# Second MLP's down projection with tokens as the moving side, and an output that is turned before it is stored

**Profiler page.** How to read it: one execution, slowest core, us unless ns; L and a number is a source line. 1 busy time by engine, 2 the same in 40 slices (tenths; PEclk the granted TensorE clock), 3 DMA queues, 4 the chain that set the end, 5 groups by cost and what they waited for, 6 DMA issues and landing times.

```text
span 926.5 us, 16870 instructions
## 1 busy us (share of the span) xinstructions
PE 920.1 (99%) x6197; PEld 852.9 (92%) x6197; DVE 630.5 (68%) x1314; ACT 462.9 (50%) x914; POOL 187.0 (20%) x270
## 2 busy tenths in 40 slices
PE   8999999999999999999999999999999999999998
PEld 6999988888888888888999999999999999999998
DVE  7698787576676667556667375757676758564757
ACT  7787667665676567434344244515253334334232
POOL 4344343333323225246322000000000000000000
DMA  9999689875998739736853586766887676866663
GB/s 207 253 255 354 177 230 289 226 221 189 263 251 267 215 108 268 266 138 215 316 206 103 207 333 245 261 239 250 302 312 248 245 263 244 325 245 250 229 249 136
DMA packets 175073, 222.36 MB, mean 240 GB/s; under 512 B 108688, under 2 KB 129680, under 8 KB 172688
## 3 DMA queue, kind: packets, MB, share of 16 engines
q1 hardware_dynamic: 158048, 170.42, 57.0%
q0 software_dynamic: 15200, 50.34, 16.7%
q10 hardware_dynamic: 1744, 0.52, 0.3%
HBM read 178.78 MB, written 42.47 MB: 239 GB/s over the span
## 4 chain that ended last, share of the span: by engine, by line
PE 98%; DVE 1%; DMA 0%; issue 0%; ACTq 0%; DVEq 0%
PE ps L748 17%; PE ps L750 16%; PE ps L749 16%; PE ps L889 14%; PE ps L887 14%; PE ps L888 14%; PE ps L740 2%; PE ps L703 2%; PE ps L716 2%; DMA k_nat<-in_k 0%; DVE probs_b L1227 0%; DVE q_t L1265 0%; PE ps L677 0%; PE ps L678 0%; DVE row_inv L1254 0%
## 5 line engine op out<-in xcount | busy, mean ns | idle before, releaser
L748 PE MATMUL ps<-x_hi,gv_hi 128*128 128x512 f32 (+2 forms) x488 | 178.7, 366 | 0.8 <-DVE neg_max L1227 0.8
L750 PE MATMUL ps<-x_hi,gv_lo 128*128 128x512 f32 (+2 forms) x488 | 178.0, 365 | 0.0
L749 PE MATMUL ps<-x_lo,gv_hi 128*128 128x512 f32 (+2 forms) x488 | 177.9, 365 | 0.0
L887 PE MATMUL ps<-xc,wc 128*128 128x384 f32 x504 | 170.2, 338 | 0.0
L888 PE MATMUL ps<-xc,wc 128*128 128x384 f32 x504 | 170.2, 338 | 0.0
L889 PE MATMUL ps<-xc,wc 128*128 128x384 f32 x504 | 170.2, 338 | 0.0
L1413 DVE TENSOR_TENSOR tt<-ps,tt 128x384 f32<-128x384 f32 x108 | 59.1, 556 | 83.5 <-PE ps L889 83.1
L889 PE MATMUL ps<-wc,hc_lo 128*128 128x256 f32 x378 | 106.9, 283 | 0.0
L887 PE MATMUL ps<-wc,hc_hi 128*128 128x256 f32 x378 | 106.9, 283 | 0.0
L888 PE MATMUL ps<-wc,hc_hi 128*128 128x256 f32 x378 | 106.9, 283 | 0.0
L251 POOL DMA_DIRECT2D w_raw<-in_moe_w_gate x60 | 45.7, 762 | 300.7 <-DVE wo_lo L1304 295.0
(11 more groups left out here) (116 smaller groups left out, 1673.0 us busy)
## 6 DMA issues: line engine op xcount, KB each, us to landing
wc<-wprep SPq DMA_DIRECT2D x54, 1024.0 KB, 6.9
wc<-wprep SPq DMA_DIRECT2D x54, 768.0 KB, 5.7
wprep<-p_out SPq DMA_DIRECT2D x18, 1792.0 KB, 7.0
w_raw<-in_moe_w_gate POOLq DMA_DIRECT2D x60, 256.0 KB, 4.1
w_raw<-in_moe_w_val POOLq DMA_DIRECT2D x60, 256.0 KB, 5.0
w_raw<-in_moe_w_out POOLq DMA_DIRECT2D x60, 256.0 KB, 5.2
v_nat<-in_v SPq DMA_DIRECT2D x40, 128.0 KB, 6.3
xr<-x_dram SPq DMA_DIRECT2D x3, 1536.0 KB, 10.2
```

Source lines behind the costliest of these rows:

```text
L748: pe.matmul(dst, w_h, m_h, start=first, stop=False)
L749: pe.matmul(dst, w_h, m_l, start=False, stop=False)
L750: return pe.matmul(dst, w_l, m_h, start=False, stop=last)
L887: pe.matmul(dst, s_h, m_h, start=opens, stop=False, skip_group_check=True)
```

**Old kernel.**

| | us |
|---|---|
| median of 3 runs | 929.03 (928.52 to 929.91) |
| profiled execution | 928.4 |
| its span | 926.5 |
| TensorE busy | 920.1 (99%) |
| VectorE busy | 630.5 (68%) |
| ScalarE busy | 462.9 (50%) |
| GpSimd busy | 187.0 (20%) |

**Reference program.**

```python
x = windowed_attention(q, k, v)            # 2304 tokens x 512
x = (sigmoid(x @ w_gate) * (x @ w_val)) @ w_out     # first MLP, 512 -> 1536 -> 512
a, b = x @ w_a, x @ w_b                    # second MLP, "up" pairs of the kernel
out = ((a * b) @ w_out).astype(np.float32) # "down" pairs of the kernel; out is [2304, 512]
```

**Patch.** Down pairs now use the form of the up pairs: weights are stationary and 384 tokens move. The accumulator `acc_t` therefore holds output columns on partitions and tokens along the free axis. VectorE transposes it in place, in blocks of 32x32: the whole of it, in four instructions, behind the last down pair of the first two supers, and block by block between the adds of the last pair. A 32x32 transpose leaves pieces of 32 output columns (128 bytes) of one token together, so the stores move 128-byte pieces: 16 issues for a super, from SyncE's queue after a weight load in the first pair of the next super; the last super's go out on the queues of SyncE and ScalarE.

```diff
-            for s in range(SUPERS - 1):
-                ...
-                pool.dma_start(out[s * SUPER:(s + 1) * SUPER, :].rearrange("(i p) n -> p i n", p=P),
-                               acc[:, :, :]).then_inc(out_stored, 16)
+        def store_out(eng, s):
+            for t in range(KT):
+                eng.wait_ge(out_turned, KT * s + t + 1)
+                for a in range(0, P, BLOCK):
+                    eng.dma_start(
+                        out[s * SUPER:(s + 1) * SUPER, t * P + a:t * P + a + BLOCK].rearrange("(n c) d -> c n d", c=BLOCK),
+                        acc_t[a:a + BLOCK, t, :].rearrange("c (n d) -> c n d", d=BLOCK)).then_inc(out_stored, 16)
+        def store_last(eng, i, j, u, parts):
+            eng.wait_ge(last_turned, 2 * LAST_TURNS.index((i, j)) + u + 1)
+            at, t = (SUPERS - 1) * SUPER + j * BW, 2 * i + u
+            for a in parts:
+                rows = slice(a * BLOCK, (a + 1) * BLOCK)
+                eng.dma_start(
+                    out[at:at + BW, t * P + a * BLOCK:t * P + (a + 1) * BLOCK].rearrange("(n c) d -> c n d", c=BLOCK),
+                    acc_of(ALL_PAIRS - 1, i, j, u)[rows, :].rearrange("c (n d) -> c n d", d=BLOCK)).then_inc(
+                        last_stored, 16)
...
             for n in range(4, 2 * ALL_PAIRS):
                 load_wc(n)
                 if n == 2 * PAIRS2 + 3:
                     load_xr(2)
+                if n % (2 * PAIRS2) == 3 and n > 3:
+                    store_out(sp, n // (2 * PAIRS2) - 1)
...
+            for i, j in LAST_TURNS:
+                store_last(sp, i, j, 0, range(4))
+            store_last(sp, 1, 0, 1, range(2))
+            # ScalarE's queue:
+            for i, j in LAST_TURNS:
+                store_last(act, i, j, 1, range(4) if (i, j) != LAST_TURNS[-1] else range(2, 4))
...
-                    for tile in UNIT_TILES[u]:
-                        rows = slice(tile * P, (tile + 1) * P)
-                        for t in range(2):
-                            w_h, w_l = (wc[:, slot, :, i, at + t * P:at + (t + 1) * P] for i in range(2))
-                            to = (tile - UNIT_TILES[u][0]) * HALF_DM
-                            mm = three(bank(b, to, to + HALF_DM), hc_hi[:, t, k, rows], hc_lo[:, t, k, rows], w_h, w_l,
-                                       opens and tile == UNIT_TILES[u][0] and t == 0, t == 1)
+                for t in range(2):
+                    w_h, w_l = (wc[:, slot, u, i, at + t * P:at + (t + 1) * P] for i in range(2))
+                    if kind_of(g)[0] == "up":
                         m_h, m_l = (xc[:, x_at, i, t * BW:(t + 1) * BW] for i in range(2))
+                    else:
+                        m_h, m_l = hc_hi[:, t, k, :], hc_lo[:, t, k, :]
+                    mm = three(full(b), w_h, w_l, m_h, m_l, opens and t == 0, t == 1)
...
+            def turn_last(i, j, u):
+                dve.wait_ge(((c11, c12), (c21, c22))[i][j][u], ALL_PAIRS)
+                a = acc_of(ALL_PAIRS - 1, i, j, u)
+                dve.transpose(a, a).then_inc(last_turned, 1)
...
                 if more and q == 8:
                     x_lo_of(s + 1, 6)
+                    for made in (c11, c22, c12, c21):
+                        for u in range(2):
+                            dve.wait_ge(made[u], g + 1)
+                    for t in range(KT):
+                        dve.transpose(acc_t[:, t, :], acc_t[:, t, :]).then_inc(out_turned, 1)
```

More of the change, by code:

```diff
@@ L69 @@
 TILES = BW // P
-UNIT_TILES = (range(0, 2), range(2, TILES))
+OUT_IN = 4 * KT * 16
+LAST_TURNS = [(0, 0), (1, 1), (0, 1), (1, 0)]
 XC_SLOTS, WC_SLOTS = 13, 3
@@ L180, in attention_mlp_program @@
         hc_raw = place("hc_raw", A_HC_LO, [P, 2, K, BW])
-        acc = place("acc", A_ACC, [P, 2 * TILES, DM])
+        acc_t = place("acc_t", A_ACC, [P, KT, SUPER])
         tt = place("tt", A_TT, [P, 7, BW])
@@ L224, in attention_mlp_program @@
         hc_hi_ready, hc_lo_ready = sem("hc_hi_ready"), sem("hc_lo_ready")
-        out_stored, last_stored = sem("out_stored"), sem("last_stored")
+        out_turned, out_stored = sem("out_turned"), sem("out_stored")
+        last_turned, last_stored = sem("last_turned"), sem("last_stored")
         mlp1 = (moe_w_gate, moe_w_val, moe_w_out)
@@ L303, in full @@
             return ps[:, i, 0:BW]
[L305 to L310, removed]
         def result(g, u, i):
-            if kind_of(g)[0] == "up":
-                return full(i)
-            return by_tile(bank(i, 0, len(UNIT_TILES[u]) * HALF_DM))
+            return full(i)
         def ch(g, u):
@@ L327, in held_at @@
         def held_at(g, u, i):
-            if kind_of(g)[0] == "up":
-                return tt[:, 2 * i + u, :]
-            return by_tile(tt[:, 2 * i:2 * i + 2, :].rearrange("p u n -> p (u n)")[:, unit_columns(u)])
+            return tt[:, 2 * i + u, :]
         def t11(g, u):
@@ L342, in attention_mlp_program, with acc_of @@
         c21_up = tt[:, 6, :]
-        def acc_of(i, j, u):
-            tiles = UNIT_TILES[u]
-            return acc[:, j * TILES + tiles[0]:j * TILES + tiles[-1] + 1, i * HALF_DM:(i + 1) * HALF_DM]
+        def acc_of(g, i, j, u):
+            return acc_t[:, 2 * i + u, j * BW:(j + 1) * BW]
         def x_block(i, j):
@@ L459, in _ @@
                     weight_sums(prep_at(s - W_SLOTS))
-            for s in range(SUPERS - 1):
-                for made in (c11, c22, c12, c21):
-                    for u in range(2):
-                        pool.wait_ge(made[u], PAIRS2 * (s + 1))
-                pool.dma_start(out[s * SUPER:(s + 1) * SUPER, :].rearrange("(i p) n -> p i n", p=P),
-                               acc[:, :, :]).then_inc(out_stored, 16)
[L467 to L474, removed]
+        def store_out(eng, s):
[14 more added lines that the diff above has]
+                        last_stored, 16)
         def load_q(eng, i):
@@ L644, in _ @@
                     load_xr(2)
[L645 to L651, removed]
+                if n % (2 * PAIRS2) == 3 and n > 3:
[3 more added lines that the diff above has]
+            store_last(sp, 1, 0, 1, range(2))
+            sp.wait_ge(out_stored, OUT_IN * (SUPERS - 1))
+            sp.wait_ge(last_stored, 2 * OUT_IN)
         @block.tensor
@@ L891, in product @@
                 opens = k in (0, 1, 3)
-                if kind_of(g)[0] == "up":
-                    x_at = (K * (g // PAIRS2) + k) % XC_SLOTS
-                    for t in range(2):
-                        w_h, w_l = (wc[:, slot, u, i, at + t * P:at + (t + 1) * P] for i in range(2))
+                x_at = (K * (g // PAIRS2) + k) % XC_SLOTS
+                for t in range(2):
+                    w_h, w_l = (wc[:, slot, u, i, at + t * P:at + (t + 1) * P] for i in range(2))
+                    if kind_of(g)[0] == "up":
                         m_h, m_l = (xc[:, x_at, i, t * BW:(t + 1) * BW] for i in range(2))
-                        mm = three(full(b), w_h, w_l, m_h, m_l, opens and t == 0, t == 1)
-                else:
-                    for tile in UNIT_TILES[u]:
-                        rows = slice(tile * P, (tile + 1) * P)
-                        for t in range(2):
-                            w_h, w_l = (wc[:, slot, :, i, at + t * P:at + (t + 1) * P] for i in range(2))
-                            to = (tile - UNIT_TILES[u][0]) * HALF_DM
-                            mm = three(bank(b, to, to + HALF_DM), hc_hi[:, t, k, rows], hc_lo[:, t, k, rows], w_h, w_l,
-                                       opens and tile == UNIT_TILES[u][0] and t == 0, t == 1)
+                    else:
+                        m_h, m_l = hc_hi[:, t, k, :], hc_lo[:, t, k, :]
+                    mm = three(full(b), w_h, w_l, m_h, m_l, opens and t == 0, t == 1)
                 mm.then_inc(prod[u], 1)
@@ L1098, in snapshot1 @@
                     if g >= PAIRS2:
-                        act.wait_ge(out_stored, 16 * (g // PAIRS2))
-                    to = acc_of(0, 0, u)
+                        act.wait_ge(out_stored, OUT_IN * (g // PAIRS2))
+                    to = acc_of(g, 0, 0, u)
                 act.copy(to, ch(g, u)).then_inc(snap1[u], 1)
@@ L1106, in snapshot5 @@
                 act.wait_ge(free22, held(g))
-                act.copy(acc_of(1, 1, u) if opening(g) else t22(g, u), b5(g, u)).then_inc(snap5[u], 1)
+                act.copy(acc_of(g, 1, 1, u) if opening(g) else t22(g, u), b5(g, u)).then_inc(snap5[u], 1)
             def snapshot2(g, u):
@@ L1112, in snapshot2 @@
                 act.wait_ge(free12, held(g))
-                act.copy(acc_of(0, 1, u) if opening(g) else t12(g, u), ch(g, u)).then_inc(snap2[u], 1)
+                act.copy(acc_of(g, 0, 1, u) if opening(g) else t12(g, u), ch(g, u)).then_inc(snap2[u], 1)
             def copy21(g, u):
@@ L1118, in copy21 @@
                 if opening(g):
-                    act.copy(acc_of(1, 0, u), ch(g, u)).then_inc(c21[u], 1)
+                    act.copy(acc_of(g, 1, 0, u), ch(g, u)).then_inc(c21[u], 1)
                 else:
```

(33 more changed lines are left out.)

**Predicted.** TensorE was taken to bound the kernel where the change acts. The terms -3 (down pairs), +5 (waits) and +3 (end) gave about 934 us, range 927 to 947; slower by over 0.2% had chance 0.68.

**Effect.** Slower: a run takes 1.5% more time than it did.

The changed kernel takes 942.31 us (942.06 to 942.88), against 928.77 us for the kernel before on the same chip: a ratio of 1.0147, interval [1.0132, 1.0163], so 13.5 us slower. The profiled execution's span is 940.7 us.

What follows compares the result with a forecast made beforehand.

Steps and rivals of the forecast that it cites:

- TensorE's waiting for weights: Start of a super, weight load queued behind the small-piece stores: waits of 4 to 5 us in the first, 1 in the second.
- low clock behind the two waits: TensorE's clock after its waits for weights: the prediction gave no term for it.
- longer end: Kernel's end: last transpose, two issues and backlog of small pieces end some 6 us behind TensorE, 3 us more than before.
- back from the nine down pairs: Second MLP's down pairs: each goes from 15.1 to 14.8 us at 0.176 us a start, nine give back about 3.0 us.
- the rival: Store-order experiment, next super's first pairs: no DMA room whatever the order, TensorE loses 5 us or more; no chance given.
- two issues: Kernel's end, behind the last transpose: two store issues counted within the some 6 us behind TensorE; no separate size.
- The price of a piece: Stores of a super's output: 0.9 ns per 128-byte piece, so 11 us a super against 4.3 us before.

**Why the prediction was wrong.**

The change gives the down pairs (the matmul groups of the down projection, nine in all) the form of the up pairs, and pays with an output that VectorE turns in 32x32 blocks and that leaves in 128-byte pieces. The forecast was slower by about 5 us, to 934 us within 927 to 947: 3 us back from the down pairs, 5 us of waiting for weights, 3 us of a longer end. 942.3 us was measured, 13.5 us slower. Its direction and its mechanism held; its sizes did not.

The spans of the two profiled executions differ by 14.2 us (926.5 to 940.7). Read from the trace, against the forecast, in us:

| term | forecast | measured |
|---|---|---|
| TensorE's waiting for weights | 5 (4 to 5, and 1) | 9.1 (6.3 + 2.8, from start to start) |
| low clock behind the two waits | none | 4.6 (2.9 + 1.7) |
| longer end (2.8 to 8.3 behind TensorE) | 3 | 5.5 |
| back from the nine down pairs | -3 | -4.9 |
| sum | 5 | 14.3 |

**The step that failed** is the sum's account of a wait: the wait was put at 5 us and cost 9.1, and the lower clock that follows a wait, 4.6 us here, was put at nothing without a reason. The end was put 2.5 us too low besides, and the gain 1.9 us too low, which hid part of it.

**The main cause** of the loss. The store of a super (768 tokens, a third of the output) in 12,288 pieces of 128 bytes stood in SyncE's queue ahead of a weight load that TensorE needs. The 16 issues held the queue for 17.3 and 14.2 us, the load left behind them and was there 8.4 and 8.5 us later, and TensorE sat idle for 6.1 and 2.6 us. Moved behind that load, with the same pieces on the same queue, the stores left one wait of 1.8 us, and the kernel took 930.6 us instead of 942.3. Left ahead of the load, but in pieces of 3 KB, they left 0.7 us of waiting, and the kernel took 927.6 us (there the last super went out in pieces of 1.5 KB too, which shortened the end by 2 us). So it takes both, the place and the small pieces. That the DMA engines had no room for the pieces whatever the order was the rival: of it remains the 1.8 us wait in the super whose store shares the time with a 1.5 MB load of x.

**The wait was put at 5 us and was 9.1.** For the first super the prediction dated the end of the store at 27.6 us into the up pair that runs meanwhile (29.6 us long) and let the load follow in 5.8 us (2 MB at 364 GB/s). The date was nearly right: the load left 27.2 us behind the first load of that stretch (681.3 against 654.1 us). But from its issue it took 8.4 us: 2.4 us in which the DMA engines moved only 134 GB/s, the last of the pieces and the start of the load, and 6.0 us at 387 GB/s. So the bytes took about what was forecast, and the 2.4 us ahead of them had no term. In the second super, without the load of x, the load took 8.5 us (819.26 to 827.75), and 2.8 us were lost where the prediction had put 1.

**The clock had no term at all.** Behind the 6.1 us wait the granted clock was 0.52 for 6.3 us, and matmuls started 0.32 us apart instead of 0.173: the lower of the two levels, 1.2 GHz. That stretch cost 2.9 us. Behind the 2.6 us wait the mean clock of ten microseconds was 0.83, and the pair there took 1.7 us longer. In the run with the stores behind the load, 1.8 us of waiting brought the same 0.83 and the same 1.7 us; 0.7 us of waiting, in the run with large pieces, brought no drop, and the clock was 1.0 in the 10 us behind it. So the price did not go with the wait's length: half as much again for the longest wait, as much again for the shortest that had one. The Trainium skill (TensorE: Matmul & The Clock Gate, "Part 1: The HAM clock gate") has TensorE go back to half rate after it has been idle; the two paces of this trace, 0.32 and 0.173 us, are in keeping with that.

**The end was put at 3 us more and was 5.5 more.** Three things lie in it. With the new matmul form alone, without turns and in eight issues, the end is 3.0 us behind TensorE. With the turns and 32 issues but large pieces it is 6.3 us. With 128-byte pieces it is 8.3 us. So 3.3 us go to the turns and the number of issues together, which no run took apart, and 2.0 us to the pieces. (In the traces VectorE's last operation ends 0.6 us behind TensorE without turns and 2.3 with them, so some 1.7 of the 3.3 us lie ahead of that operation's end.) That VectorE would fall a little behind was right: its last turn ended 2.3 us behind TensorE, after two adds and two turns for each product. But SyncE's queue had 18 issues of its own, which lasted from 928.5 to 938.9 us, 4.1 us beyond that last turn. The prediction counted "two issues" there, as if the queue were empty when the last block came.

**The gain was put at 3.0 us and was 4.9.** The prediction took the pace of the up pairs, 0.176 us, for the down pairs in the same form. They ran at 0.173 us, so a down pair took 14.56 us and not 14.8, where it took 15.10 before. With the form alone the kernel took 923.7 us, 4.3 us less than before.

**The price of a piece was about right.** The prediction estimated 0.9 ns for a 128-byte piece from a mixed stretch; while the first store went out alone the DMA engines moved some 160 GB/s at a busy share near 1, which is 0.8 ns. The same engines moved about 400 GB/s of large pieces just before. The Trainium skill (DMA: Bandwidth & Descriptors, "Specifications") gives 512 bytes as the least transfer for full rate; that these 128-byte pieces move at 0.4 of the large pieces' rate agrees. What set the 0.8 ns is open: an issue of 768 pieces takes 0.57 us and the next follows 0.04 us later, which is 0.8 ns a piece too, and with two queues issuing at the end the engines moved some 175 GB/s, 0.7 ns a piece.

**What to carry to other kernels.**

A layout change that makes the matmuls cheaper has to pay for how the result leaves the chip: count the pieces of the store, and look at what stands behind it in the same queue, because a load that cannot be issued has its whole time to landing still ahead of it (8.4 us here, not the 5.8 of its bytes). Issue the loads that the bound engine needs first, and the store behind them; here one line's move was worth 11 us. When a wait of TensorE is expected, add a term for the clock behind it (1.7 to 2.9 us here for waits of 1.8 us and more), and at the end of a kernel count all issues of a queue, not those of the last block.

**What the runs showed of the hardware that was not expected.**

The same 128x384 matmul form ran at two paces: 0.176 us a start in the up pairs and 0.173 us in the down pairs. No run here tells why.

A wait of 1.8 us was followed by 1.7 us lost to a lower clock, as much as behind one of 2.6 us; behind one of 0.7 us there was no drop. Where between the two a drop begins was not tried.

In one queue, issues of 768 small pieces took 0.57 us each while the DMA engines kept up (a store issue's median from issue to landing is 2.6 us), and 2.6 to 3.7 us where transfers of weights and x were still ahead of them, as the chain of the changed kernel shows:

```profile
664.80 2.80 SPq L453
667.64 2.55 SPq L453
670.23 3.65 SPq L453
...
674.49 0.57 SPq L453
```
